# Attention thresholds on VectorE, and the normalising moved between the two thresholdings of a step

## What was changed

ScalarE no longer makes the thresholds of a step from maximum and offset. The negated maximum and the offset now lie side by side in `bounds`, and VectorE sums the two and negates them in one `tensor_reduce` for both units, after their maxima. In the loop `normalise(i - 2)` now stands behind `weights(2 * i)`, where it stood ahead of it. The order of TensorE's instructions is as it was, and ScalarE's but for the thresholds.

```diff
-    neg_huge = sb("neg_huge", [P, 1])
-    neg_offset = sb("neg_offset", [P, 1])
+    huge = sb("huge", [P, 1])
     q_scale = sb("q_scale", [P, 1])
-    neg_max = sb("neg_max", [P, 6])
+    bounds = sb("bounds", [P, 6, 2])
+    neg_max, offsets = bounds[:, :, 0], bounds[:, :, 1]
...
-        def threshold(first, last):
-
-            cols = slice(col_of(first), col_of(last) + 1)
-            act.wait_ge(max_done, last + 1)
-            nc.scalar.activation(thresh[:, cols], neg_max[:, cols], ACT.Identity, scale=-1.0,
-                                 bias=neg_offset[:]).then_inc(thr_done, 1)
...
             if i == 0:
                 first_queries_high(2)
-            threshold(2 * i, 2 * i + 1)
             if i > 0:
                 spread_inverse(i - 1)
             exponent(2 * i + 1)
...
-        nc.vector.tensor_scalar(neg_offset[:], tau_sb[:], -1.0, neg_huge[:], ALU.mult, ALU.min).then_inc(tau_ready, 1)
+        nc.vector.tensor_scalar(offsets, tau_sb[:].broadcast_to([P, 6]), 1.0, huge[:], ALU.mult, ALU.max
+                                ).then_inc(tau_ready, 1)
...
+        def threshold(first, last):
+
+            dve.wait_ge(max_done, last + 1)
+            if first == 0:
+                dve.wait_ge(tau_ready, 3)
+            nc.vector.tensor_reduce(thresh[:, col_of(first):col_of(last) + 1], bounds[:, col_of(first):col_of(last) + 1],
+                                    AX.X, ALU.add, negate=True).then_inc(thr_done, 1)
...
             maximum(2 * i + 1)
+            threshold(2 * i, 2 * i + 1)
+            weights(2 * i)
             if i > 1:
                 normalise(dve, i - 2)
-            weights(2 * i)
             weights(2 * i + 1)

         maximum(2 * STEPS - 2)
         reciprocal_sums(STEPS - 2)
         maximum(2 * STEPS - 1)
+        threshold(2 * STEPS - 2, 2 * STEPS - 1)
         weights(2 * STEPS - 2)
```

More of the change, by code:

```diff
@@ L561, in scalar @@
         first_queries_high(1)
-        act.wait_ge(tau_ready, 3)
         def g_high(c):
@@ L588, in scalar @@
         exponent(2 * STEPS - 2)
-        threshold(2 * STEPS - 2, 2 * STEPS - 1)
         token_high(0)
@@ L616, in vector @@
         dve.wait_ge(tau_ready, 1)
-        nc.vector.tensor_scalar(neg_huge[:], tau_sb[:], 0.0, -3.0e38, ALU.is_lt, ALU.mult).then_inc(tau_ready, 1)
+        nc.vector.tensor_scalar(huge[:], tau_sb[:], 0.0, 3.0e38, ALU.is_lt, ALU.mult).then_inc(tau_ready, 1)
         dve.wait_ge(tau_ready, 2)
-        nc.vector.tensor_scalar(neg_offset[:], tau_sb[:], -1.0, neg_huge[:], ALU.mult, ALU.min).then_inc(tau_ready, 1)
+        nc.vector.tensor_scalar(offsets, tau_sb[:].broadcast_to([P, 6]), 1.0, huge[:], ALU.mult, ALU.max
+                                ).then_inc(tau_ready, 1)
         def first_keys_low(a):
```

## What the kernel has to compute

```python
# q, k, v: (4, 8, 576, 64); tau = 0.02
scores = scale * np.matmul(q, k.transpose(0, 1, 3, 2))
thresh = np.max(scores, axis=-1, keepdims=True) - tau
scores = np.where(scores >= thresh, scores, -1000000000.0)
scores = scores - np.max(scores, axis=-1, keepdims=True)
attn = np.exp(scores)
attn = attn / (np.sum(attn, axis=-1, keepdims=True) + 1e-09)
x = np.matmul(attn, v)                       # then to (4, 576, 512)
# token mixing and perceptron on x
h = x.transpose(0, 2, 1) @ U @ V             # rank 32
u = x + h.transpose(0, 2, 1)
x = u + np.maximum(u @ w_ch1, 0.0) @ w_ch2
# causal convolution of 5 taps as a sigmoid gate
out = sigmoid(conv(x)) * (x @ w_val) @ w_out
```

## Baseline

| | us |
|---|---|
| time, median of 3 (832.35 to 834.96) | 834.66 |
| the profiled execution's own time | 833.7 |
| its span | 831.9 |
| TensorE busy (98% of the span) | 811.6 |
| VectorE busy (53%) | 441.3 |
| ScalarE busy (46%) | 380.6 |
| GpSimd busy (46%) | 384.9 |

### Its profile

The page is one execution under the profiler, slowest core; times in us unless marked ns, Lnnn a source line. Parts: engine busy times, 40 slices in busy tenths (PEclk is TensorE's granted clock), DMA queues, the critical chain, the costliest instruction groups (busy, mean ns, idle before and its releaser), DMA issues.

```text
span 831.9 us, 19267 instructions
## 1 busy us (share of the span) xinstructions
PE 811.6 (98%) x7864; PEld 744.7 (90%) x7864; DVE 441.3 (53%) x994; ACT 380.6 (46%) x846; POOL 384.9 (46%) x310
## 2 busy tenths in 40 slices
PE   7999999999999899999999999999999999999998
PEld 6777777777777789999999999999999999998987
DVE  5999999999998965332241322313223223366231
ACT  5888888888888853222121221212112112334232
POOL 5998775677773000073190550914607339047000
PEclk8999999999999999999999999999999999999999
DMA  5433233222331012100000000000000102222221
GB/s 148 107 106 93 73 104 106 73 71 71 87 104 49 2 47 82 51 1 29 2 1 29 1 30 1 1 29 2 30 1 1 55 7 74 83 83 84 93 79 64
DMA packets 28774, 44.76 MB, mean 54 GB/s; under 512 B 5456, under 2 KB 15504, under 8 KB 28688
## 3 DMA queue, kind: packets, MB, share of 16 engines
q1 hardware_dynamic: 25648, 38.61, 15.8%
q10 hardware_dynamic: 3040, 4.93, 1.6%
HBM read 34.09 MB, written 8.85 MB: 52 GB/s over the span
## 4 chain that ended last, share of the span: by engine, by line
PE 93%; ACT 2%; issue 2%; DVE 1%; SPq 1%; DMA 0%; ACTq 0%; DVEq 0%
PE psum L368 10%; PE psum L204 10%; PE psum L382 9%; PE psum L893 8%; PE psum L892 8%; PE psum L894 8%; PE psum L879 8%; PE psum L877 8%; PE psum L878 8%; PE psum L1181 2%; PE psum L1182 2%; PE psum L1183 2%; PE psum L1198 2%; PE psum L1199 2%; PE psum L1200 2%
## 5 line engine op out<-in xcount | busy, mean ns | idle before, releaser
L1025 DVE SCALAR_TENSOR_TENSOR h_lo<-psum,h_hi 128x288 fp32r<-128x288 f32 x128 | 58.6, 458 | 244.1 <-ACT h_hi L946 244.1
L946 ACT ACTIVATE h_hi<-psum 128x288 fp32r<-128x288 f32 x128 | 52.7, 412 | 255.6 <-PE psum L879 254.6
L879 PE MATMUL psum<-u_split,w_lo 128*128 128x288 f32 x508 | 150.4, 296 | 0.0
L877 PE MATMUL psum<-u_split,w_hi 128*128 128x288 f32 x508 | 150.2, 296 | 0.0
L878 PE MATMUL psum<-u_split,w_hi 128*128 128x288 f32 x508 | 150.0, 295 | 0.0
L1099 POOL TENSOR_TENSOR conv<-x_t,cw 128x576 f32<-128x576 f32 x14 | 16.1, 1151 | 274.2 <-DVE x_t L1033 273.6
L651 DVE SCALAR_TENSOR_TENSOR probs<-psum,thresh,exp_scores 128x576 f32<-128x576 f32 x160 | 126.6, 817 | 7.4 <-ACT exp_scores L495 4.5
L495 ACT ACTIVATE exp_scores<-psum,neg_max 128x576 f32<-128x576 f32 x160 | 119.2, 745 | 1.3 <-DVE neg_max L642 1.3
L642 DVE TENSOR_REDUCE neg_max<-psum 128x1 f32<-128x576 f32 x160 | 118.4, 746 | 0.4 <-PE psum L368 0.4
L368 PE MATMUL psum<-qk_split 64*128 64x288 f32 x640 | 104.6, 341 | 4.0 <-DVE probs L651 2.7
L524 ACT COPY probs_t<-psum 128x512 f32<-128x512 f32 (+3 forms) x156 | 99.8, 640 | 15.6 <-PE psum L382 15.0
(11 more groups left out here) (138 smaller groups left out, 1736.3 us busy)
## 6 DMA issues: line engine op xcount, KB each, us to landing
qk_raw<-in_qk SPq DMA_DIRECT2D x60, 216.0 KB, 3.7
out<-o_sb ACTq DMA_DIRECT2D x17, 256.0 KB, 2.0
v_main<-in_v SPq DMA_DIRECT2D x16, 256.0 KB, 2.8
w_stage<-in_w SPq DMA_DIRECT2D x16, 256.0 KB, 3.4
conv<-in_w SPq DMA_DIRECT2D x16, 256.0 KB, 2.6
conv_dram<-conv SPq DMA_DIRECT2D x7, 576.0 KB, 2.8
gates<-conv_dram SPq DMA_DIRECT2D x7, 576.0 KB, 3.6
w_val_stage<-in_w_val SPq DMA_DIRECT2D x4, 256.0 KB, 3.1
```

Of the source, the lines that this page charges most:

```text
L877: nc.tensor.matmul(out, w1_hi[:, cols], u_hi[:, half, d], start=(d == 0), stop=False)
L879: mm = nc.tensor.matmul(out, w1_lo[:, cols], u_hi[:, half, d], start=False, stop=(d == DB - 1))
```

## A guess before measuring

The prediction took a ring over VectorE, TensorE and ScalarE in attention to set a step of 3.78 us instead of 3.58 us. About 0.2 us more in 77 steps, some 16 us, led to 852 us, range 843 to 862 us.

## On the chip

The edit cost 1.7% of the run time.

The changed kernel takes 848.48 us (median of 4 runs, 848.44 to 849.35) against 834.69 us for the kernel before (4 runs): a ratio of 1.0174, with a 95% interval of 1.0155 to 1.0193. The profiled execution took 848.48 us, with a span of 846.7 us.

What follows compares the result with a forecast made beforehand.

Steps and rivals of the forecast that it cites:

- What bounds the stage: Attention, a step of 3.58 us: TensorE, ScalarE and VectorE nearly full together; a chain over one step of 3.78 us takes over.
- VectorE's one wait of 0.32 us a step: VectorE in attention, before the normalising: it idles about 0.32 us a step for the weighed values; the change fills this.
- The ring: Attention, weights to next step's weights through VectorE, TensorE and ScalarE: 1.06, 0.06, 0.76, 1.06, 0.75 and 0.09, together 3.78 us.
- the handover from VectorE to TensorE: Attention, between the end of the normalising and the start of the next scores: taken as 0.06 us.
- the exponential with its handover: ScalarE in attention, last part before the next weights: exponential 0.75 us and its handover to VectorE 0.09 us.
- The threshold costs nothing there: VectorE in attention: the threshold of about 0.2 us fits in VectorE's new idle time and adds nothing to the step.
- The sum: Whole kernel: about 0.2 us more in 77 of 80 steps, some 16 us, with handovers 0.3 us and 23 us; nothing behind attention changes.
- The other side: Attention: scores have their bank in time, VectorE's 3.45 us sets the step, 0.12 us less, about 825 us; chance of faster 0.08.

## Review

### Why the prediction was right

The main cause of the measured outcome is the place of the normalising in VectorE's order. The normalising frees the PSUM bank that TensorE's next scores go to, those of a step's first unit (one head of the step's two). Placed behind a first unit's weights, the operation that keeps the exponentials above the threshold, it makes TensorE's scores wait 0.66 us a step (42.4 us in 64 waits between 60 and 300 us), and the step grows from 3.58 to 3.78 us. With the normalising put back ahead of the weights, and the thresholds left on VectorE, the kernel took 820.83 us instead of 848.48 us; with the normalising moved alone, and the thresholds on ScalarE, it took 866.07 us. The kernel before took 834.69 us beside the changed kernel, a ratio of 1.0174 (1.0155 to 1.0193), and 833.07 us beside these two runs.

- **What bounds the stage.** The prediction read VectorE's one wait of 0.32 us a step as what the change fills, and looked for a chain of waits that the new order closes. That held: the wait is gone, and a longer chain through TensorE and ScalarE sets the step. The size is that of one wait, and four steps of five have one (16.7 us in 52 waits between 60 and 290 us); the mean over all steps is 0.26 us.
- **The ring.** The prediction added up a ring, a chain that leads from one step's first weights to the next step's: weights and normalising on VectorE, a handover, both score groups on TensorE, transposes and their copy, exponential on ScalarE. It made that 3.78 us, and the trace of the changed kernel has 1.02 + 0.12 + 0.78 + 1.08 + 0.78 = 3.78 us. Every link is there, but that the sum is met to the hundredth is luck, as small errors cancel: the handover from VectorE to TensorE is twice as long as taken (0.12 for 0.06 us), and the exponential with its handover 0.06 us shorter (0.78 for 0.84 us). With the normalising moved one further place, behind the weights of both units, the step grew to 4.62 us. That is this ring with a second pass of weights in it.
- **Why it is a ring at all.** The scores are written to columns 0 to 287 of the bank in whose columns 0 to 127 the weighed values lie. Without the wait they would overwrite values that VectorE has not read. The Trainium skill, PSUM — Partial Sum Buffer, section "PSUM bank collisions raise a hardware error", adds that PSUM is to be guarded with semaphores by bank and quadrant (a quadrant is 32 partitions) and not by address, and that the hardware doesn't arbitrate between two engines on the same bank and quadrant. By that page other columns of the same bank would need the wait too. No run here shows a collision; what the runs show is the price of the wait.
- **The threshold costs nothing there.** Right: it ends 0.23 us before the weights start, and with the threshold's sum made twice in every step the kernel took 849.06 us, 0.6 us more for 80 more operations, each of which adds 0.07 us to VectorE's chain.
- **The sum.** The forecast was 16 us for 77 steps at 0.2 us, up to 23 us, and 852 us in all. The spans differ by 14.8 us (846.7 less 831.9), the medians by 13.8 us. That the 16 us look met is in part luck. Behind the first two steps, in 77 steps, the changed kernel took 17.0 us more (289.55 for 272.55 us up to the last weights), 0.22 us a step: the forecast took one step of 3.58 us for all, but one step of five was shorter before and grew by 0.41 us. What the sum left out is the start, which gave back 2.2 us: the weights behind the first two steps began at 16.65 us instead of 18.88 us. The first weights began at 8.88 us instead of 10.24 us; before, VectorE waited 1.42 us there for a threshold that stood behind other work on ScalarE. Most of the rest came in the second step, 3.85 us for 5.03 us. The granted clock was 0.50 from 12 to 18 us before, where it was 0.72 on the average in the changed kernel, and in the kernel before the weighing of the values took 1.97 us in that step and 1.09 us in later ones. Why the stretch at the lower clock was shorter stays open.
- **The other side.** The prediction put the fast side at 825 us, with a step of 3.45 us set by VectorE alone. It needs the scores to have their bank in time, and they had not. Where they do, with only the thresholds moved, the kernel took 820.83 us at 3.40 us a step. That chain had been summed 0.05 us too long, which is 4 us over 77 steps.

So the change puts together a gain and a larger loss. By the spans, moving the thresholds alone gives 13.2 us (831.9 to 818.7), and the order then costs 28.0 us (818.7 to 846.7). With the thresholds left on ScalarE, the order costs 32.5 us (831.9 to 864.4), since ScalarE's threshold then lies on the ring and the step takes 4.02 us: the weights start 0.10 us after it has ended.

### What to carry to other kernels

An operation that looks like filler on its own engine may be what frees a buffer: before it is moved, look up who waits for its semaphore, and add up the ring that the move closes, engine by engine, over one step. Here an idle time of 0.32 us on VectorE, in four steps of five, was filled at the price of a wait of 0.66 us on TensorE in each; the step itself grew by some 0.2 us. An equal step time in forecast and trace is no proof of the terms: compare them one by one. Where a change has two parts, time each alone: the thresholds on VectorE without the new order made the kernel 1.5% faster.

### What the runs showed of the hardware

- VectorE's threshold reads the maximum that the operation just ahead of it on the same engine wrote, with a semaphore between them. It starts 0.77 us after the start of that maximum (189.11 less 188.34), whose row is 0.73 us long, so it begins about 0.04 us after that row's end. A reciprocal that doesn't read the maximum ahead of it starts 0.67 us after that maximum's start (188.27 less 187.60), under its row. The dependence thus costs some 0.1 us in that place. The sum of 128x4 to 128x2 elements itself takes 0.16 us. These times are of the run with only the thresholds moved.
- From the end of VectorE's normalising to TensorE's first weight load for the scores that wait for it the trace of the changed kernel has 0.12 us (186.00 to 186.12). From the end of the first unit's weights to the second unit's scores the trace of the kernel before has 0.06 us (181.70 to 181.76).
- With the normalising last, and TensorE waiting for up to 1.6 us in each step, the granted clock averaged 0.90 to 0.93 in the windows of 100 us in attention. From 151 to 157 us it stood at 0.50, which is the level of 1.2 GHz, and the step there, from 152.04 to 157.50 us, took 5.46 us where the same step of other pairs took some 4.54 us. Before the clock fell TensorE had waited 1.33 us for the normalising, up to 149.44 us. With waits of 0.66 us, in the changed kernel, it stayed at 1.00 from 20 us on. The Trainium skill, TensorE: Matmul & The Clock Gate, section "Part 1: The HAM clock gate", has the clock follow how busy TensorE has been, with these two levels; the rows agree, as behind the first 20 us of a run only the kernel whose TensorE waits longest had dips.
